# Attention and two feed-forward layers on one core: blocks of two, three, three and four query tiles instead of four blocks of three

**Trace summary.** How to read it: one execution, slowest core, us unless ns; L and a number is a source line. 1 busy time by engine, 2 the same in 40 slices (tenths; PEclk the granted TensorE clock), 3 DMA queues, 4 the chain that set the end, 5 groups by cost and what they waited for, 6 DMA issues and landing times.

```text
span 631.3 us, 10366 instructions
## 1 busy us (share of the span) xinstructions
PE 622.7 (99%) x3706; PEld 586.1 (93%) x3706; DVE 444.9 (70%) x703; ACT 376.1 (60%) x853; POOL 358.1 (57%) x441
## 2 busy tenths in 40 slices
PE   8999999999999999999999999999999999999996
PEld 7889999999999999999999999998999999999995
DVE  5655756354655656443577789989999799988995
ACT  4754766366444545443222577777877777778774
POOL 6899866122333334330222469887777677767773
PEclk9999999999999999999999999999999999999999
DMA  7786311052021402000443210021001100001001
GB/s 253 233 256 232 109 43 43 1 164 84 1 85 44 142 12 73 19 2 0 134 134 117 89 63 2 0 101 51 1 1 72 57 24 0 1 2 50 1 0 56
DMA packets 28972, 43.36 MB, mean 69 GB/s; under 512 B 4080, under 2 KB 19440, under 8 KB 28400
## 3 DMA queue, kind: packets, MB, share of 16 engines
q1 hardware_dynamic: 28912, 42.61, 20.5%
HBM read 36.31 MB, written 6.29 MB: 67 GB/s over the span
## 4 chain that ended last, share of the span: by engine, by line
PE 97%; ACT 1%; issue 1%; POOL 0%; DVE 0%; ACTq 0%; POOLq 0%; DVEq 0%
PE h_ps L1551 27%; PE y_ps L1874 21%; PE y_ps L1563 21%; PE s_ps L1551 11%; PE o_ps L1551 5%; PE o_ps L1681 3%; PE s_ps L1608 2%; PE s_ps L1630 2%; PE s_ps L1604 1%; PE y_ps L1604 1%; PE o_ps L1691 1%; PE y_ps L1651 1%; PE h_ps L1542 1%; PE o_ps L1651 1%; PE y_ps L1630 0%
## 5 line engine op out<-in xcount | busy, mean ns | idle before, releaser
L1551 PE MATMUL h_ps<-xT,weights 128*128 128x384 f32 x960 | 190.2, 340 | 0.4 <-DVE sq L1246 0.3
L1551 PEld LDWEIGHTS h_ps<-xT,weights 128*128 128x128 f32 x960 | 167.4, 188 | 3.7 <-issue 2.5
L1563 PE MATMUL y_ps<-hid,weights 128*128 128x384 f32 x768 | 149.7, 338 | 0.0
L1874 PE MATMUL y_ps<-weights,hid 128*128 128x512 f32 x576 | 141.8, 392 | 0.0
L1563 PEld LDWEIGHTS y_ps<-hid,weights 128*128 128x128 f32 x768 | 132.8, 188 | 0.5 <-issue 0.5
L1874 PEld LDWEIGHTS y_ps<-weights,hid 128*128 128x128 f32 x576 | 107.1, 188 | 19.3 <-POOL hid L789 0.3
L880 ACT ACTIVATE sq<-sq 128x384 f32<-128x384 f32 x64 | 33.4, 522 | 105.1 <-DVE sq L1246 105.1
L789 POOL TENSOR_TENSOR hid<-p_buf,hid 128x384 fp32r<-128x384 f32 x63 | 64.1, 1018 | 46.9 <-ACT hid L1109 46.8
L1207 DVE TENSOR_TENSOR hid<-sq,hid 128x384 fp32r<-128x384 f32 x64 | 47.2, 738 | 60.1 <-ACT hid L839 60.1
L1236 DVE RECIPROCAL s_ps<-q_buf 128x384 f32<-128x384 f32 x32 | 81.9, 2560 | 3.3
L780 POOL TENSOR_TENSOR q_buf<-h_abs,q_buf 128x384 f32<-128x384 f32 x64 | 65.7, 1026 | 17.9 <-ACT q_buf L856 14.6
(11 more groups left out here) (148 smaller groups left out, 875.9 us busy)
## 6 DMA issues: line engine op xcount, KB each, us to landing
weights_raw<-in_w_pack SPq DMA_DIRECT2D x32, 512.0 KB, 3.9
bk_raw<-in_k_pack SPq DMA_DIRECT2D x24, 256.0 KB, 3.6
q_pair<-in_q_pack SPq DMA_DIRECT2D x21, 256.0 KB, 3.5
bv<-in_v_pack SPq DMA_DIRECT2D x24, 128.0 KB, 2.1
y_scratch<-xT SPq DMA_DIRECT2D x2, 1536.0 KB, 6.1
xT<-y_scratch SPq DMA_DIRECT2D x2, 1536.0 KB, 6.7
out_y<-out_stage SPq DMA_DIRECT2D x3, 768.0 KB, 3.6
inv_cols<-in_q_pack SPq DMA_DIRECT2D x3, 256.0 KB, 4.5
```

Of the source, the lines that this page charges most:

```text
L1551: ins = nc.tensor.matmul(by_tile(bank), weights[:, i, wp, W_IN, t * P:(t + 1) * P], x_part(parity, xp, t), start=(t == 0 and n == 0), stop ...
L1563: ins = nc.tensor.matmul(y_ps[:, m, 0:NT], weights[:, i, wp, W_OUT, m * P:(m + 1) * P], hid[:, i % 2, gp, :], start=(i == 0 and n == 0), s ...
L1874: ins = nc.tensor.matmul(y_bank(turn, t), hid2[:, i % RING, gp, t * P:(t + 1) * P], weights[:, i, wp, W_OUT, :], start=(i == 0 and n == 0) ...
```

**Old kernel.**

- Time, median of 3 runs: 632.15 us (632.06 to 632.57)
- The profiled execution, its time / its span in the profile: 633.04 us / 631.3 us
- TensorE busy (PE) / its weight loads (PEld): 622.7 us (99%) / 586.1 us
- VectorE (DVE) / ScalarE (ACT) / GpSimd (POOL) busy: 444.9 / 376.1 / 358.1 us
- Granted TensorE clock: 0.998 of full speed
- Chain that ended last: PE 97%
- Idle time of PE that another engine ended, in all: 2.7 us (2.1 of it at the start, on GpSimd)

**Task.**

```
scores = (q @ k.T) / sqrt(64)
keep = (pos_k < n_sink) | (0 <= pos_q - pos_k < window)
a = softmax(where(keep, scores, -1e9))
x = (a @ v) as (1536, 512) rows
h = maximum(x @ w_in, 0);       x = (h * h) @ w_out
h = x @ w2_in
g = (a0 + a1*h + a2*h^2 + a3*h^3) / (1 + |b0|*|h| + |b1|*h^2 + 1e-6)
out = g @ w2_out
```

**Modification.** The blocks of the first layer hold 2, 3, 3 and 4 tiles. The first stretch has 22 units instead of 30, and the events of each block cover the pairs 11 to 21, 21 to 35 and 35 to 49. The transposed activations get a seventh slot and the last block its own wider buffers. Weight tiles are loaded in another order, GpSimd has six of them ahead of its first key split instead of five, and the ninth and tenth group of keys and queries are split by ScalarE and VectorE like the later ones. The second layer takes its tiles in the order (5, 6, 7), (9, 10, 11), (0, 1, 8), (2, 3, 4). The diff, cut to its core:

```diff
     UNITS = H * QT
+    TILES_OF = (2, 3, 3, 4)
+    START = (0, 2, 5, 8, 12)
+    SLOT_OF = (0, QT, 0, QT)
+    SLOTS = 2 * QT + 1
+    LEAD_TILES = TILES_OF[0]
+    WIDEST = TILES_OF[-1] * P
...
-    LEAD = 30
+    LEAD = 22
     EARLY = 8
+    THIRD_QUERIES = 5
+    LAST_PAIRS = (11, 21, 35, 49)
...
+        xT = sb("xT", [P, SLOTS, 2, KC, P], F32R, x_mem)
+        x_mem.close()
+        sb("xT_first", [P, SLOTS - 1, 2, KC, P], F32R)
...
+        sb("xT_last", [P, 2, KC, P], F32R)
...
+            return inv_cols[:, :] if k % 3 == 2 and k <= THIRD_QUERIES else q_pair[:, q_slot(k), :]
...
+        def block_of(qt):
+            return max(blk for blk in range(BLOCKS) if START[blk] <= qt)
+
+        def slot_of(qt):
+            return SLOT_OF[block_of(qt)] + qt - START[block_of(qt)]
+
+        def slots_of(blk):
+            return slice(SLOT_OF[blk], SLOT_OF[blk] + TILES_OF[blk])
+
+        def at_once(qt):
+            return qt + 1 in START or qt == DIVIDED - 1
+
+        def wide(blk):
+            return TILES_OF[blk] * P
+
+        def hid_of(blk):
+            return (hid_wide if TILES_OF[blk] > QT else hid)[:, :, :, 0:wide(blk)]
+
+        def sq_of(blk):
+            return (sq_wide if TILES_OF[blk] > QT else sq)[:, :, 0:wide(blk)]
 
...
-            first = PAIRS * QT * (blk + 1) + 1 if blk else LEAD // 2
+            first, last = LAST_PAIRS[blk], LAST_PAIRS[blk + 1]
             found = [("B", first)]
-            for p in range(first + 1, PAIRS * QT * (blk + 2) + 2):
+            for p in range(first + 1, last + 1):
                 found.append(("A", p))
-                if p < PAIRS * QT * (blk + 2) + 1:
+                if p < last:
                     found.append(("B", p))
...
-                half = e + (e // 5 if blk else min(e, 1) + e // 6)
+                half = e + (min(e, 1) + e // 6, e // 28 + (2 if e > 8 else 0), 0)[blk]
...
+        def split_at(k):
+
+            return {EARLY: 2 * EARLY - 2, EARLY + 1: 2 * EARLY}.get(k, 2 * k - 3)
+
+        def split_group(n):
+            found = [k for k in range(EARLY, GROUPS) if split_at(k) == n]
+            return found[0] if found else None
+
...
+        def turn_tiles(turn, banded):
+
+            if banded:
+                return ((5, 6, 7), (9, 10, 11), (0, 1, 8), (2, 3, 4))[turn]
+            return tuple(QT * ((turn + 2) % BLOCKS) + t for t in range(QT))
...
+                    if k < EARLY + 4:
+                        sp.wait_ge(bk_low, 2 * (k - EARLY - 1))
...
-                if EARLY + 3 <= k:
+                if EARLY + 2 <= k:
                     sp.wait_ge(kq_ready, k - EARLY - 1)
+                elif THIRD_QUERIES + 3 <= k:
+                    sp.wait_ge(u_scored, GROUP * (k - 1))
...
+            WEIGHTS_BEHIND = {4: (2,), 5: (3,), 6: (4,), 7: (5, 6), 8: (7, 8, 9), 9: (10, 11), 10: (12, 13), 11: (14, 15)}
...
-                    load_weights(0, k - 2)
+                    for i in WEIGHTS_BEHIND[k]:
+                        load_weights(0, i)
...
-            def split_kq(k):
-
-                pool.wait_ge(k_loaded[k % 4], 16 * (k // 4 + 1))
-                wait_queries(pool, k)
-                r = k % 2
-                pool.tensor_scalar(bq_hi[:, r, :], queries(k), 1.0, 0.0, ALU.mult, ALU.add
-                                   ).then_inc(bq_high, 1)
-                split_k(heads_of(k), own_cols(k), bk_low)
-                lows[0] += 1
-                pool.wait_ge(bq_high, k - EARLY + 1)
-                pool.wait_ge(bk_low, lows[0])
-                for n in range(2):
-                    at = slice(2 * P * n, 2 * P * (n + 1))
-                    ins = pool.tensor_tensor(bq_lo[:, r, at], queries(k)[:, at], bq_hi[:, r, at].bitcast(F32),
-                                             ALU.subtract)
-                ins.then_inc(kq_ready, 1)
...
-                for i in range(5):
+                for i in range(6):
                     weight_high(0, i)
                     weight_low(i, w_high, i + 1)
                 pool.wait_ge(ks_loaded, 16)
-                for split in (split_earlier, split_kq):
-                    for k in (EARLY, EARLY + 1):
-                        split(k)
-                for i in range(5, EARLY_W):
+                for k in (EARLY, EARLY + 1):
+                    split_earlier(k)
+                for i in range(6, EARLY_W):
                     weight_high(0, i)
...
                 late_weight(EARLY_W)
-                halves(JOINED // 2)
-                halves(JOINED // 2 + 1)
                 late_weight(EARLY_W + 1)
                 late_weight(EARLY_W + 2)
-                halves(JOINED // 2 + 2)
+                halves(JOINED // 2)
                 late_weight(EARLY_W + 3)
-                halves(JOINED // 2 + 3)
+                halves(JOINED // 2 + 1)
                 late_weight(EARLY_W + 4)
                 late_weight(EARLY_W + 5)
+                halves(JOINED // 2 + 2)
+                late_weight(EARLY_W + 6)
+                halves(JOINED // 2 + 3)
+                late_weight(EARLY_W + 7)
                 halves(JOINED // 2 + 4)
                 halves(JOINED // 2 + 5)
-                late_weight(EARLY_W + 6)
-                late_weight(EARLY_W + 7)
                 halves(JOINED // 2 + 6)
                 for p in range(PAIRS * DIVIDED, P_ALL):
                     if is_joined(2 * p - 2):
...
+                    if k > EARLY:
+                        act.wait_ge(kq_ready, k - EARLY)
...
-                    if kind == "B" and n % 2 and EARLY + 2 <= n // 2 + 2 < GROUPS:
-                        split_high(n // 2 + 2)
+                    if kind == "B" and split_group(n):
+                        split_high(split_group(n))
...
-                        if blk == 0 and 2 <= i < FT - EARLY_W + 2:
-                            weight_high(i + EARLY_W - 2)
+                        if blk == 0 and 5 <= i < FT - EARLY_W + 5:
+                            weight_high(i + EARLY_W - 5)
...
-                    nc.vector.tensor_scalar(sq[:, i % 2, :], h_ps[:, 0:NT], 0.0, None, ALU.max).then_inc(h_read, 1)
+                    nc.vector.tensor_scalar(sq_of(blk)[:, i % 2, :], h_ps[:, 0:wide(blk)], 0.0, None, ALU.max
+                                            ).then_inc(h_read, 1)
...
-                    if kind == "A" and n % 2 == 0 and EARLY + 2 <= n // 2 + 1 < GROUPS:
-                        split_low(n // 2 + 1)
+                    if kind == "A" and split_group(n - 1):
+                        split_low(split_group(n - 1))
...
-                        ins = nc.tensor.matmul(y_ps[:, m, 0:NT], weights[:, i, wp, W_OUT, m * P:(m + 1) * P],
-                                               hid[:, i % 2, gp, :], start=(i == 0 and n == 0),
+                        ins = nc.tensor.matmul(y_ps[:, m, 0:of.shape[-1]], weights[:, i, wp, W_OUT, m * P:(m + 1) * P],
+                                               of[:, i % 2, gp, :], start=(i == 0 and n == 0),
...
+                    if EARLY <= k < EARLY + 2:
+                        pe.wait_ge(bk_low, 2 * (k - EARLY + 1))
...
-                    if 3 <= s < UNITS + 3:
+                    if 3 <= s < H * LEAD_TILES + 3:
...
-                        pe.wait_ge(tile_ready, QT * (blk + 1))
-                    first(i, blk % 2, h_ps[:, 0:NT], mm1_done, amid)
+                        pe.wait_ge(tile_ready, START[blk + 1])
+                    first(i, slots_of(blk), h_ps[:, 0:wide(blk)], mm1_done, amid)
```

More of the change, by code:

```diff
@@ L59, in build @@
     assert DM == 2 * GROUP * D and 2 * D == P and KC == PAIRS and QT == 3 and BLOCKS == 4 and H == 2 * GROUP
-    assert LEAD == UNITS + 6 and EARLY % 3 == 2 and LEAD <= GROUP * EARLY and FT == 16 and SINK_CAP * H == P
+    assert LEAD == H * LEAD_TILES + 6 and THIRD_QUERIES % 3 == 2 and LEAD <= GROUP * EARLY and FT == 16 and SINK_CAP * H == P
+    assert sum(TILES_OF) == TILES and LAST_PAIRS[0] == LEAD // 2 and LAST_PAIRS[-1] == P_ALL + 1
     y_scratch = nc.dram_tensor("y_scratch", (BLOCKS, P, QT, 2, KC, P), F32, kind="Internal").ap()
     v_t = v_rows.rearrange("b (t p) m -> b p t m", p=P)
-    out_v = out.rearrange("(n t p) m -> n p t m", t=QT, p=P)
-    ctx, raw_mem, band, general = ExitStack(), ExitStack(), ExitStack(), ExitStack()
+    out_v = out.rearrange("(t p) m -> p t m", p=P)
+    ctx, raw_mem, x_mem, band, general = ExitStack(), ExitStack(), ExitStack(), ExitStack(), ExitStack()
     with ctx:
@@ L140, in build @@
         p_buf = sb("p_buf", [P, RING, NT], F32)
+        hid_wide = sb("hid_wide", [P, 2, 2, WIDEST], F32R)
+        sq_wide = sb("sq_wide", [P, 2, WIDEST], F32)
         y_ps = psum("y_ps", [P, 4, 512])
@@ L264, in queries @@
         def queries(k):
-            return inv_cols[:, :] if k % 3 == 2 and k <= EARLY else q_pair[:, q_slot(k), :]
+            return inv_cols[:, :] if k % 3 == 2 and k <= THIRD_QUERIES else q_pair[:, q_slot(k), :]
         def q_slot(k):
-            return k % 3 if k <= EARLY else (k - EARLY - 1) % 2
```

(156 more changed lines are left out.)

57 lines of the change are left out of this document (25 added, 32 removed).

**Effect.** Run time went up by 3.0%.

The changed kernel takes 651.23 us (median of 4, 649.35 to 652.68) against 632.12 us: slower by 19.1 us, ratio 1.030 (95% interval 1.027 to 1.033). The profiled execution took 652.68 us, its span is 650.9 us.

What follows compares the result with a forecast made beforehand. The prediction took TensorE as the bound, busy 622.7 of 631.3 us. From 632.15 us it took 2.5 for cheaper units, about 0 for narrow matmuls, and added 1 for block 0: 630.6 us, range 626 to 636.

Steps and rivals of the forecast that it cites:

- the term for block 0: Block 0 of the first layer: shorter steps bring new waits for pairs and GpSimd, put at 1 us for both.
- Eight units at 1.12 us become units at 0.81 us, a gain of 2.5 us: Eight units move from the stretch ahead of the first layer into the layer, where each is cheaper: 2.5 us less.
- The lower price: Unit inside the first layer: 0.24 us of score matmuls, 0.27 of weighing matmuls, 0.30 of turns, together 0.81 us.
- Narrow matmuls are not held up by their weight loads, about 0: First layer: blocks of 2, 3, 3 and 4 tiles stream as many columns as four of 3; about 0 change.
- Both kinds of waits in block 0 together make 1 us: Block 0: joined pairs up to 3.5 us short and GpSimd with less time, together priced at 1 us.
- a pair's way from score to turn: Block 0: first score to turn takes 2.6 us; the work between is 0.7 us too little, up to 3.5 us for five pairs.
- GpSimd's speed: Block 0: eleven pieces in 8.97 us, 3.3 us for a weight tile's four, beside pair work in a 3.8 us step.
- The strongest way to a slower kernel: Block 0: GpSimd's late low parts plus joined pairs' full waits, some 6 us, making 635.6 us; slower given 0.35.
- the pairs' shortfall: Block 0: pairs joined there wait their full 0.7 us each, up to 3.5 us for five.

**Why the prediction was wrong.**

The forecast was 630.6 us: 2.5 us of gain, less 1 us of new waits in block 0, the first block of the first layer. Measured were 651.23 us, 19.1 us more than before. The step that failed is the term for block 0: it was put at 1 us, and the block lost 20 to 22 us, depending on the execution. The main cause is that its steps got shorter than the work of the other engines beside them: the kernel before, with nothing changed but a block 0 of two tiles, already lost 15.1 of the 23.0 us that fewer columns should save.

1. **"Eight units at 1.12 us become units at 0.81 us, a gain of 2.5 us" did not come true.** The stretch ahead of the first layer got 10.8 us shorter, where eight units at 1.12 us make 9.0, and blocks 1 and 2 together got 8.8 us longer, where eight at 0.81 make 6.5. The lower price has scores of split queries and keys in it, but the first 32 units are scored in plain float32 in both kernels: 64 such matmuls stand in either trace. The eight units that left the first stretch are still scored that way, now in block 0, where 16 of the 64 stand and none before. By start-to-start times in undisturbed steps of the two kernels, a pair scored in plain float32 takes some 0.9 us of TensorE's time and one scored in split parts 0.5 us, and a pair turned in four pieces takes 0.2 us more than one turned in two. For four pairs that makes about 2.6 us more work in block 0, an estimate. With it the eight units cost about as much as before (8.8 + 2.6 against 10.8). That all but block 0's loss adds up to the forecast's -2.5 us is luck, because this work is counted in the loss.

2. **"Narrow matmuls are not held up by their weight loads, about 0" was right.** Matmuls of 256, 384 and 512 columns follow each other every 0.113, 0.173 and 0.233 us, so two blocks of 2 and 4 tiles cost what two of 3 cost; block 3 got 22.2 us longer.

3. **"Both kinds of waits in block 0 together make 1 us" was wrong: the block lost 22.1 us in the profiled execution.** It has a third fewer columns, worth 23.0 us, and got 0.9 us shorter. The loss has two main parts, each measured by runs of its own:
   - **The short steps, 15.1 us in the kernel before.** With nothing but a two-tile block 0 that kernel took 623.76 us, a gain of 8.8 us; its block 0 took 80.9 us instead of 65.8 (88.8 before, less 23.0). The pair work on three engines, the splitting of weights and keys and the order of each engine's queue stay as they were, and their products now come later than the matmuls beside them. The prediction saw this for a pair's way from score to turn and for GpSimd's speed, but priced each alone, as 0.7 us per pair and as a rate. What TensorE waited for was work behind other work: in that kernel above all the unfolding of a pair behind two weight tiles' low parts (3.5 us at once), in the changed kernel also a score behind a key split and a turn behind ScalarE's queue. The mechanism was named and its size was off by more than ten times. In the changed kernel, lengthening block 0's steps again (its first tile computed three times, 664.60 us) took the loss in block 0 from 22.1 to 9.6 us, and by the medians 9.6 us of the 23.0 came back, so there the short steps are worth some 10 to 12 us.
   - **The late high parts, about 5 us.** The diff moves ScalarE's high parts of the late weight tiles from six steps ahead of use to three. The prediction spoke only of GpSimd's low parts and their rate of 3.3 us a tile; GpSimd had time enough and waited 17.3 us for ScalarE. With the weights loaded earlier and the high parts back at six steps the time was 646.09 us, with the earlier loads alone 651.29 us; block 0 took 80.9 and 85.8 us. Against the changed kernel's profiled execution, its slowest, block 0 is 7.0 us shorter. The late place in the kernel before, with GpSimd's order fitted to it, cost 9.2 us (641.41 us): late high parts hurt beside long steps too, though the price of the fitted order is in that figure.

   The parts add up: 85.8 us in block 0 are 65.8 due, 4.9 for the late high parts and 15.1 for the rest. But that the rest is 15.1 us as in the narrowed kernel is partly chance. The changed kernel has the four pairs in plain float32 in it, and the narrowed one runs block 0 at a lower granted clock (0.94 against 0.98).

4. **A wait was priced at its length, and it costs more.** In block 0 of the changed kernel TensorE idled 12.0 us (88.0 - 76.01 busy), 0.65 before. Behind the two longest waits, 3.2 and 3.0 us, it worked at half the full clock, 1.2 GHz, until about 75 and 92 us; some 12 us of busy time at that level are about 6 us lost. The Trainium skill, "TensorE: Matmul & The Clock Gate", section "HAM oscillation — how this bites in real kernels", describes this kind of loss for matmuls that wait for DMA: the wait throttles the clock, and the matmuls behind it start slow. This case's trace agrees for a wait on another engine, with a granted clock of 0.50 and matmuls of twice the length behind it. Of the other 5 us or so, about 2.6 are the four pairs of point 1; the rest, some of it in gaps that the modelled ends of matmuls cover, was not measured apart.

5. **The strongest way to a slower kernel was named, and capped too low.** It was put at 6 us, for GpSimd's low parts falling behind and for the pairs' shortfall. The low parts did come late, but for want of the high parts, and with the clock and the other queues it came to 20 to 22 us.

That moving the ninth and tenth key group to ScalarE and VectorE costs time of its own is likely, but its price is not shown. In the changed kernel TensorE waits twice for the low part of split queries, 1.0 and 1.4 us, and these are the first pair of the ninth and the first of the tenth group; with the high parts earlier the first of these waits is 2.3 us, with slow matmuls behind it, and in the narrowed kernel before, where GpSimd splits them, there is none. Undoing the move alone was not tried.

**What to carry to other kernels.**

When a step that hides other engines' work is made shorter, list what each of them does in that step in the order of its queue, and ask for every product when it leaves the queue, not how long it takes: here a block made smaller with the work beside it left as it was gave back only 8.8 us of 23. For a product made in two stages on two engines, look at the place of the first stage: here 17 us of idle time on the second engine were the sign that it came late. When work is moved to where it is cheaper, check that the cheaper form is the one it gets there. Count a wait of some microseconds on TensorE with the slow matmuls that come behind it.

**What the runs showed of the hardware.**

- fp32r matmuls on 128 x 128 weights followed each other every 0.113, 0.173 and 0.233 us at 256, 384 and 512 columns, 0.060 us for each 128 more. Their weight loads, shown at 0.19 us each, did not slow even the matmuls of 0.113 us.
- In the changed kernel with its weights loaded and their high parts made earlier, a wait of 2.3 us (58.7 to 61.0 us, for the low part of split queries) was followed by the lower clock as well:

```profile
59.00:61.00 2.00, 0.00 (x0) 1.00 0.98 339
61.00:63.00 2.00, 2.00 (x12) 0.70 0.64 242
63.00:65.00 2.00, 2.00 (x12) 0.50 0.92 329
```

  In the changed kernel a wait of 1.4 us at 78.5 us was not (1.00 throughout). How long a wait has to be is not settled by these runs.
